# Attention, experts and MLP on one core: four score banks at the start, shared value sums, and three reorderings

**Profile.** The page is one execution under the profiler, slowest core; times in us unless marked ns, Lnnn a source line. Parts: engine busy times, 40 slices in busy tenths (PEclk is TensorE's granted clock), DMA queues, the critical chain, the costliest instruction groups (busy, mean ns, idle before and its releaser), DMA issues.

```text
span 444.2 us, 8152 instructions
## 1 busy us (share of the span) xinstructions
PE 435.1 (98%) x3356; PEld 373.2 (84%) x3356; DVE 189.4 (43%) x416; ACT 163.2 (37%) x357; POOL 71.3 (16%) x78
## 2 busy tenths in 40 slices
PE   8899999999999999999999999999999999999997
PEld 6789988889899988889888888888888888888885
DVE  6676468884676476533444442210111111111110
ACT  2676147774773258752222222221111113111112
POOL 3378500000101407102333330000000000000000
PEclk9999999999999999999999999999999999999999
DMA  8975128603336153000324210001000002000002
GB/s 237 260 167 175 50 72 238 171 4 80 81 101 212 52 134 135 2 1 1 116 98 142 72 49 0 2 34 61 1 0 1 0 0 97 0 0 1 0 1 94
DMA packets 25349, 32.70 MB, mean 74 GB/s; under 512 B 14720, under 2 KB 14736, under 8 KB 25312
## 3 DMA queue, kind: packets, MB, share of 16 engines
q1 hardware_dynamic: 24656, 29.57, 23.1%
q0 software_dynamic: 656, 2.60, 1.8%
HBM read 25.87 MB, written 3.15 MB: 65 GB/s over the span
## 4 chain that ended last, share of the span: by engine, by line
PE 87%; ACT 4%; DVE 3%; DMA 2%; SPq 2%; issue 1%; DVEq 0%; ACTq 0%
PE ps L1061 21%; PE ps L1063 21%; PE ps L1062 21%; PE ps L1134 5%; PE ps L1115 4%; PE ps L1014 3%; PE ps L1043 2%; PE ps L1100 2%; PE ps L1027 2%; SPq L321 2%; PE ps L1102 2%; ACT probs L569 2%; DMA vT<-in_v_cols 1%; PE ps L1142 1%; ACT probs L529 1%; DVE neg_max L833 1%
## 5 line engine op out<-in xcount | busy, mean ns | idle before, releaser
L881 DVE SCALAR_TENSOR_TENSOR h_lo<-ps,h_hi 128x512 fp32r<-128x512 f32 x48 | 33.1, 691 | 139.4 <-ACT h_hi L608 139.1
L608 ACT ACTIVATE h_hi<-ps 128x512 fp32r<-128x512 f32 x48 | 28.8, 600 | 141.7 <-PE ps L1063 141.7
L1062 PE MATMUL ps<-h_lo,w2b_hi 128*128 128x512 f32 x156 | 61.0, 391 | 0.0
L1063 PE MATMUL ps<-h_hi,w2b_lo 128*128 128x512 f32 x156 | 60.9, 391 | 0.0
L1061 PE MATMUL ps<-h_hi,w2b_hi 128*128 128x512 f32 x156 | 60.8, 390 | 0.0
L1063 PE MATMUL ps<-y_hi,wf_lo 128*128 128x512 f32 x96 | 37.9, 395 | 0.0
L1061 PE MATMUL ps<-y_hi,wf_hi 128*128 128x512 f32 x96 | 37.8, 393 | 0.0
L1062 PE MATMUL ps<-y_lo,wf_hi 128*128 128x512 f32 x96 | 37.7, 393 | 0.0
L1061 PEld LDWEIGHTS ps<-h_hi,w2b_hi 128*128 128x128 f32 x156 | 29.3, 188 | 6.7
L1062 PEld LDWEIGHTS ps<-h_lo,w2b_hi 128*128 128x128 f32 x156 | 29.3, 188 | 6.5
L833 DVE TENSOR_REDUCE neg_max<-ps 128x1 f32<-128x768 f32 (+5 forms) x48 | 27.7, 619 | 16.4 <-ACT probs L569 8.4
(11 more groups left out here) (144 smaller groups left out, 862.7 us busy)
## 6 DMA issues: line engine op xcount, KB each, us to landing
v_win<-in_v_rows SPq DMA_DIRECT2D x24, 195.0 KB, 3.1
stage<-in_w_up SPq DMA_DIRECT2D x8, 512.0 KB, 3.9
w_stage<-in_w_down SPq DMA_DIRECT2D x16, 256.0 KB, 4.5
kT<-in_k_cols SPq DMA_DIRECT2D x8, 400.0 KB, 6.2
q_bd<-in_q_tiles SPq DMA_DIRECT2D x48, 64.0 KB, 3.9
vT<-in_v_cols SPq DMA_DIRECT2D x8, 384.0 KB, 6.4
q_b<-q_a SPq DMA_DIRECT2D x16, 192.0 KB, 3.3
out_t<-out_sb SPq DMA_DIRECT2D x11, 256.0 KB, 2.1
```

Source lines behind the costliest of these rows:

```text
L608: nc.scalar.activation(h_hi[:, n % 2, :], bank(4 + n % 2), ACT.Relu).then_inc(h_hi_made, 1)
L881: nc.vector.scalar_tensor_tensor(h_lo[:, n % 2, :], bank(4 + n % 2), 0.0, h_hi[:, n % 2, :], ALU.max, ALU.subtract).then_inc(h_ready, 1)
L1062: mm(out, w_hi, x_lo, start=False, stop=False, skip_group_check=True)
L1063: return mm(out, w_lo, x_hi, start=False, stop=stop, skip_group_check=True)
```

**Timings so far.**

- median of 3 runs: 446.3 us
- the profiled execution: 445.96 us, span 444.2 us
- granted TensorE clock over the span: 1.0 of full speed
- TensorE matmuls busy: 435.1 us (98%)
- DVE busy: 189.4 us (43%)
- ScalarE busy: 163.2 us (37%)
- GpSimd busy: 71.3 us (16%)
- TensorE's share of the chain that ended last: 87%
- largest named wait of TensorE: transposition of local probabilities, for an exp: 2.4 us in 4 waits

**Reference program.**

```python
# 1. attention: window |i-j| < 16, and one summary per block of 32
k_sum = k.reshape(B, H, nb, block, D).max(axis=3)
v_sum = v.reshape(B, H, nb, block, D).mean(axis=3)
scores_s = scale * einsum(q, k_sum) + log(block)
a = softmax(concat([where(mask_l, scale * q @ k.T, -1e9), scores_s]))
x = a @ concat([v, v_sum])
# 2. experts: top 2 of 4, each a causal attention over the same tokens
logits = x @ w_gate
for e in range(4):
    q, k, v = x @ wq[e], x @ wk[e], x @ wv[e]
    ye = softmax(causal(scale * q @ k.T)) @ v @ wo[e]
    out += gate[e] * ye
# 3. mixing along the tokens, then an MLP with residual
u = x + (x.T @ U @ V).T
y = u + maximum(u @ w_ch1, 0) @ w_ch2
```

**Modification.** In batch 0 the scores of tiles 2 and 3 go to banks 4 and 5, so four tiles of scores are issued ahead of the first transposition; the ring of row maxima has four slots in place of two. GpSimd makes the block sums of V for two pairs instead of one, DVE for the other two, and the sum rows are transposed earlier in TensorE's order (ScalarE's copy of them too). In batch 1 the first value product is issued between two transpositions, and the third Y copy comes later on ScalarE (behind an exp) and on DVE (behind two normalizations). In the experts' stage the second part of the key projection of experts 2 and 3 is issued behind the transposition of the first couple, and its high and low copies one step later. The last output block is copied in two halves to a tile of its own and stored in two halves.

```diff
+        def score_bank(b, t):
+            return 4 + t % 2 if b == 0 and t in (2, 3) else t % 2
...
-            for n in range(NTT * KC):
+            for n in range(NTT * KC - 1):
...
+            for part, made in ((0, last_left), (1, last_right)):
+                a = HALF * part
+                sp.wait_ge(made, 1)
+                sp.dma_start(out_t[KC - 1, :, TOK - TT + a:TOK - TT + a + HALF], out_last[:, a:a + HALF]
+                             ).then_inc(last_stored, 16)
...
-            first_value_sums()
+            first_value_sums(0)
+            first_value_sums(1)
...
@@ ScalarE, batch 0 @@
                     local_exp(b, 0)
                     local_exp(b, 1)
+                    local_exp(b, 2)
                     local_evacuate(b, 0)
-                    local_exp(b, 2)
+                    local_exp(b, 3)
                     local_evacuate(b, 1)
-                    local_exp(b, 3)
+                    summary_rows(b)
+                    local_exp(b, 4)
                     local_evacuate(b, 2)
-                    local_exp(b, 4)
+                    local_exp(b, 5)
                     local_evacuate(b, 3)
-                    summary_rows(b)
-                    local_exp(b, 5)
...
@@ ScalarE, experts @@
-                    if k < 2:
+                    if k in (0, 2):
                         for e in (2, 3):
-                            k_high(b, e, TA * k, TA if k == 0 else S)
+                            k_high(b, e, TA * (k // 2), TA if k == 0 else S)
...
@@ ScalarE, end @@
-            for c in range(KC):
+            for c in range(KC - 1):
                 evacuate(NTT - 1, c)
+            act.wait_ge(acc_done, NTT * KC)
+            nc.scalar.activation(out_last[:, 0:HALF], bank(acc_bank(NTT - 1, KC - 1), 0, HALF), copy
+                                 ).then_inc(last_left, 1)
+            nc.scalar.activation(out_last[:, HALF:TT], bank(acc_bank(NTT - 1, KC - 1), HALF, TT), copy
+                                 ).then_inc(last_right, 1)
...
@@ DVE, batch 0 @@
-                    for t in range(4):
+                    for t in range(6):
                         local_max(b, t)
                         key_window(b, t + 2)
-                        if t + 1 < PAIRS:
-                            value_sums(b, t + 1)
-                    for t in (4, 5):
-                        local_max(b, t)
-                        key_window(b, t + 2)
+                        if t in (2, 3):
+                            value_sums(b, t)
...
@@ DVE, batch 1 @@
                     key_window(b, 7)
-                    y_low(b - 1, 2)
...
                     local_norm(b, 2 * j - 5)
+                    if b > 0 and j == 3:
+                        y_low(b - 1, 2)
...
@@ DVE, experts @@
-                    if k in (1, 2):
+                    if k in (1, 3):
                         for e in (2, 3):
-                            k_low(b, e, TA * (k - 1), TA if k == 1 else S)
+                            k_low(b, e, TA * (k // 2), TA if k == 1 else S)
...
@@ TensorE, waits of the scores and the values @@
-                if t >= 2:
+                if b == 0 and 2 <= t < 6:
+                    if t >= 4:
+                        pe.wait_ge(probs_ready, t - 3)
+                elif t >= 2:
                     pe.wait_ge(probs_ready, b * NT + (t - 1))
...
                 elif b > 0:
                     pe.wait_ge(y_lo_made, b * 3 - 2 + t)
+                else:
+                    pe.wait_ge(probs_ready, 3 + t)
...
@@ TensorE, order @@
                     local_scores(b, 0)
                     local_scores(b, 1)
+                    local_scores(b, 2)
+                    local_scores(b, 3)
                     pe.wait_ge(ident_made, 1)
                     local_transpose(b, 0)
-                    local_scores(b, 2)
-                local_transpose(b, 1)
-                local_scores(b, 3)
-                local_transpose(b, 2)
-                local_scores(b, 4)
-                local_transpose(b, 3)
-                local_scores(b, 5)
-                if b == 0:
+                    local_transpose(b, 1)
+                    local_scores(b, 4)
+                    local_transpose(b, 2)
                     sum_rows(b)
-                local_values(b, 0)
-                local_values(b, 1)
+                    local_scores(b, 5)
+                    local_transpose(b, 3)
+                    local_values(b, 0)
+                    local_values(b, 1)
+                else:
+                    local_transpose(b, 1)
+                    local_scores(b, 3)
+                    local_transpose(b, 2)
+                    local_scores(b, 4)
+                    local_values(b, 0)
+                    local_transpose(b, 3)
+                    local_scores(b, 5)
+                    local_values(b, 1)
...
                     if k < COUPLES:
                         couple_scores(b, k)
-                    if k == 1:
-                        queries_keys(b, 3, TA, S)
...
                     if 0 <= k - 2 < COUPLES:
                         couple_transpose(b, k - 2)
+                    if k == 2:
+                        queries_keys(b, 3, TA, S)
```

More of the change, by code:

```diff
@@ L51 @@
 L_RING = 4
+M_RING = 4
 CYCLES = NT // 2
@@ L127, in build @@
         v_sums = sb("v_sums", [P, 2, 2, KEYS], F32)
-        neg_row_max = sb("neg_row_max", [P, 2, PAIRS], F32)
+        neg_row_max = sb("neg_row_max", [P, M_RING, PAIRS], F32)
         den = sb("den", [P, 2, PAIRS], F32)
@@ L257, in out_block @@
         def out_block(n):
-            return out_last[:] if n == NTT * KC - 1 else out_sb[:, n % 3, :]
+            return out_sb[:, n % 3, :]
         def names(text):
@@ L299, in build @@
             "w2_hi_made w2_first w2_ready hidden_done h_hi_made h_ready ff_done")
-        acc_done, copied = names("acc_done copied")
+        acc_done, copied, last_left, last_right, last_stored = names(
+            "acc_done copied last_left last_right last_stored")
         block = ctx.enter_context(nc.Block())
@@ L392, in _ @@
                 sp.dma_start(out_t[c, :, TT * tile:TT * tile + TT], out_block(n)).then_inc(stored[n % 3], 16)
+            for part, made in ((0, last_left), (1, last_right)):
[3 more added lines that the diff above has]
+                             ).then_inc(last_stored, 16)
             for s in range(3):
-                sp.wait_ge(stored[s], 16 * (NTT * KC // 3))
+                sp.wait_ge(stored[s], 16 * ((NTT * KC - 1 - s + 2) // 3))
+            sp.wait_ge(last_stored, 32)
             sp.wait_ge(table_loaded, 1)
@@ L435, in _, with first_value_sums @@
             tree = y_all[:].rearrange("p i e d -> p (i e d)")[:, 0:S // 2].rearrange("p (n k) -> p n k", n=NBLK)
-            def first_value_sums():
-                rows = vT[:, 0, :].rearrange("p (n k) -> p n k", k=BLOCK)
+            def first_value_sums(p):
+                rows = vT[:, p, :].rearrange("p (n k) -> p n k", k=BLOCK)
                 pool.wait_ge(sums_zeroed, 1)
-                pool.wait_ge(vcols_loaded[0], 16)
+                pool.wait_ge(vcols_loaded[p], 16)
                 step(nc.gpsimd.tensor_tensor(tree, rows[:, :, 0:BLOCK // 2], rows[:, :, BLOCK // 2:BLOCK], ALU.add))
@@ L446, in first_value_sums @@
                     k //= 2
-                step(nc.gpsimd.tensor_tensor(v_sums[:, 0, 0, WK:KEYS].unsqueeze(2), tree[:, :, 0:1], tree[:, :, 1:2],
+                step(nc.gpsimd.tensor_tensor(v_sums[:, 0, p, WK:KEYS].unsqueeze(2), tree[:, :, 0:1], tree[:, :, 1:2],
                                              ALU.add))
                 pool.sem_inc(sums_made, 1)
-            first_value_sums()
+            first_value_sums(0)
+            first_value_sums(1)
             pool.wait_ge(vcols_loaded[PAIRS - 1], 16)
@@ L529, in local_exp @@
                     last = nc.scalar.activation(probs_l[:, t % P_RING, KEYS * p:KEYS * p + KEYS],
-                                                bank(t % 2, KEYS * p, KEYS * p + KEYS), ACT.Exp,
-                                                bias=neg_row_max[:, t % 2, p:p + 1])
+                                                bank(score_bank(b, t), KEYS * p, KEYS * p + KEYS), ACT.Exp,
+                                                bias=neg_row_max[:, t % M_RING, p:p + 1])
                 last.then_inc(probs_ready, 1)
@@ L612, in evacuate @@
                 act.wait_ge(acc_done, n + 1)
-                if 3 <= n < NTT * KC - 1:
+                if n >= 3:
                     act.wait_ge(stored[n % 3], 16 * (n // 3))
@@ L747, in local_max @@
                 dve.wait_ge(scores_done, b * NT + (t + 1))
-                nc.vector.tensor_reduce(neg_row_max[:, t % 2, :],
-                                        bank(t % 2, 0, PAIRS * KEYS).rearrange("p (c k) -> p c k", c=PAIRS),
+                nc.vector.tensor_reduce(neg_row_max[:, t % M_RING, :],
+                                        bank(score_bank(b, t), 0, PAIRS * KEYS).rearrange("p (c k) -> p c k", c=PAIRS),
```

(4 more changed lines are left out.)

**Outcome.** The kernel needs nearly the same time, 0.38% more.

The changed kernel took 447.99 us (median of 16 runs, 446.14 to 451.34), the kernel before 446.28 us (median of 16, 445.24 to 448.14). The ratio is 1.0038, with an interval from 1.0020 to 1.0056. The profiled execution took 447.98 us.

The account below looks back on a forecast made before the run. TensorE, busy 98% of the span, was taken as the bound, with 9.1 us of holes to fill. Start 1.3, head of batch 1 0.6 and experts' stage 0.7 sum to 2.6, so 446.3 becomes 443.7 us, range 442.5 to 445.1.

Parts of the forecast that it names:

- nothing moved adds work to TensorE: Whole kernel: the moved instructions were said to give TensorE no added work; no loss was counted for this.
- values at about 21.6 instead of 23.27: Start of batch 0: first local values at about 21.6 us, after sum rows at about 19.8.
- the 1.3 us said to remain: Start of batch 0: 1.3 us kept of the 1.7 by which the first values come earlier.
- 0.4 of such a loss: Start of batch 0: next transpositions wait a little for ScalarE's exps, so only 1.3 of 1.7 us is kept.
- GpSimd as an idle engine: Start of batch 0: GpSimd, idle there, takes V's second value sum, about 17.8 us for both its sums.
- Head of batch 1: TensorE's two holes of about 0.5 and 0.75 us between issues: moved values and an earlier exp fill about 0.6.
- Experts' stage: Second key part behind the first transposition: couple 2 about 1.5 us earlier, gain 0.35 per batch, 0.7 in all.
- strongest case for a slower kernel: First value couple stalls about 1 us per batch, batch 1's x transpositions held, start gains nothing: about 448; slower overall 0.04.
- Tail: Last output block: half copies and stores start earlier but need two issues; counted as 0.

**Why the prediction was wrong.**

The prediction said 443.7 us and faster; measured were 447.99, slower by 0.38%.

**Main cause, seen by no step of it: the MLP became 2.0 us slower because the tensors moved by 32 bytes.** The prediction held that nothing moved adds work to TensorE, and gave the widened ring of row maxima, which shifts all tensors behind it, no term at all. With the kernel before and that tensor alone made wider, not one instruction changed, the MLP took 231.18 us instead of 229.22 and the kernel 449.22 us (ratio 1.0070). With the changed kernel and only this tensor placed behind all others, so that the others had their old addresses, the MLP took 229.21 us and the kernel 445.65, ratio 0.9984 (0.9967 to 1.0001). Both directions agree, with the granted clock at 1.00 throughout and the matmuls back to back: each 512-column matmul takes 2.3 ns more, and some 900 of them stand in the MLP. Why 32 bytes do this is not known.

**The start: the earlier first values came, but the gain was not kept.** The step "values at about 21.6 instead of 23.27" was even short: 21.03, 2.24 us ahead. Four score tiles did run nearly back to back (10.87 to 15.5). The step that failed is the 1.3 us said to remain: 0.25 did. A cycle here is the time from one pair of local value products to the next. Of the 2.24 us, 0.7 went in the first cycle, where a transposition waits 0.70 us for a copy of ScalarE (4.92 us before, 5.6 in each of the four versions of the changed kernel); 0.4 of such a loss had been counted. In the profiled execution another 1.3 went in the next two cycles, since the earlier tiles meet GpSimd's weight splitting in another phase: key windows (DVE's copies of the keys of one tile) that take 0.35 us alone took 1.49, 1.41 and 1.15, each ending 0.21 to 0.23 us behind the end of a GpSimd instruction, and held back the next maximum. The prediction looked at GpSimd as an idle engine and not as a rival for DVE's access to SBUF. In the profiled execution of the version with the old addresses the first two windows took 0.35 and 0.45 us, the cycles were 4.73 and 4.83, and 1.46 us of the start were kept to the value projections. So the estimate of 1.3 was fair for one phase, and the other phase gives 0.25. With three of the four parts of that splitting left out of the changed kernel, the cycle in which the part still made ran took 5.94 us, and the next one, with GpSimd idle, 4.73. With both maxima of a cycle put ahead of both key windows the windows still waited, and the kernel took 448.88 us, no better than 447.99.

**Head of batch 1: 0.6 us foreseen, about 0.15 got.** From batch 1's first scores to its first x transposition it went from 24.42 to 24.27 us. Of the two holes between local transpositions that the prediction meant to fill with value products, the first closed in part, but the second stayed: the last of these transpositions waits 0.70 us for its exp instead of 0.56. The exp ahead of the Y copy did come earlier, so that the transposition starts at 119.72 instead of 119.96, but TensorE was through with the one before it by 0.38 us earlier (started at 118.37 instead of 118.75), and so waits longer.

**Experts' stage: 0.7 us foreseen, lost 0.2 in batch 0 and as much in batch 1.** The step was that moving the second part of the key projection lets couple 2 (the third couple of score tiles) come 1.5 us earlier. It came 1.28 us earlier in TensorE's order (70.28 instead of 71.56), but its scores wait for the exps of couple 0, which end at 70.23; the key projection that had stood there covered that wait. Moved away, it leaves a hole of 0.5 us at 70.28 in place of the one at 75.70. The hole moved, and didn't close. From the first couples to batch 1's first scores it took 33.25 us instead of 33.08. The prediction's strongest case for a slower kernel, a stall of 1 us at the first couple of values, didn't appear: they start at 77.62, before at 77.67. That case named 448 us, which is near the measured time by luck.

**Tail: 0 foreseen, 0.1 lost.** From the last matmul's start to the end it is 3.8 us instead of 3.7: the first half store is issued at 443.24 instead of waiting for a whole copy, but the second issue follows it, and both take 0.86 us in place of 0.33.

**What the change is worth without the addresses:** 445.65 against 446.47 us of the kernel before on the same chip, 0.8 us, with an interval that touches 1. The range given, 442.5 to 445.1, would not have held that either. What is missing are the batch 1 and experts' terms: 1.3 us foreseen, and 0.13 lost in the profiled execution, which was 1.46 us ahead at the value projections and 1.33 at the MLP.

**What to carry to other kernels.**

A change that resizes a small SBUF tensor moves every tensor behind it. In this kernel, bound by TensorE, that by itself cost 0.4% in the MLP (2.0 of 446 us), against 2.6 us that the whole change was meant to bring; so keep the old addresses while a schedule is compared (put new or grown tensors last), and measure the move on its own. Before work is moved behind a wait, ask what had covered that wait, and before a stage is moved earlier, what GpSimd does at the new time, since DVE's SBUF copies can wait for its instruction to end (1.49 us instead of 0.35 here).

**What the runs showed of the hardware that was not expected.**

- The pitch of fp32r matmuls of 512 columns depends on where tensors lie in SBUF: 229.2 ns at the old addresses (two kernels: 229.22 and 229.21 us for the MLP), 231.5 at 32 bytes further (four kernels on at least two chips: 231.18 to 231.19 us), 230.18 us for the MLP at 64 bytes further, all at a granted clock of 1.00. The pattern by operands repeats too: 236.7 ns for the low Y tile on the up-weights in all four kernels. By the sizes of the tensors the regions began at 32 over a multiple of 64 bytes before, and at a multiple of 64 after: the rounder address was the slower one, but at 64 bytes further, again 32 over a multiple, the MLP was slower than before too. The places of a matmul's own two operands don't settle it: the same pair of places gave 233.7 ns in one kernel and 227.9 in another. The rule behind it was not found.
- By the Trainium skill ("TensorE: Matmul & The Clock Gate", "Step-by-step: what each phase is for") streaming 512 columns takes 213 ns at the full clock, with a gap of 216 from start to start. Here the mean is 229 to 232 ns in every kernel, so 13 ns more at the best of the addresses tried.
- A key window of DVE that waits for a copy or subtraction of GpSimd ends 0.21 to 0.23 us behind it, in both kernels (28.44 to 29.21 before, behind a copy that ends at 28.99). At a DMA issue of GpSimd it is less plain: started 0.13 us behind the start of one, a window waited for the copy that follows and took 1.49 us; started 0.07 us behind one (in the version with the old addresses) or 0.41 us (33.24 in the changed kernel) it took 0.35. What decides it isn't shown.
- The start differs between executions of the same instructions: first values at 23.27, 23.71, 24.05 and 24.30 us in four kernels that differ in addresses alone, one profiled execution of each. Whether the addresses or the loads of the start do it isn't shown. Gains of a microsecond there want several runs.
